# The slots of tiles 7 to 12 turned by transposing DMAs instead of TensorE

## The edit

For tiles 7 and later TensorE no longer transposes the slots. GpSimd copies `xin` into two planes of 16-bit halves (`xin_half`, where `x2_1` lies), ScalarE issues a transposing DMA into `xin_plane` (where the last unit of `mix_h` lies), joins the halves into `xT_raw` (where `xT_l` lies) and rounds them into `xT_h`, and VectorE takes the rest in place. The gathers of layer 3 wait for the last join, as the first ones write `x2_1`. The loops are cut at tile 5, and units 16 and 17 are split behind the slot loop instead of in tile 8. The keys of batch 1 share one semaphore instead of four.

```diff
@@ -35,6 +35,7 @@
 NS_MIN = B * S // P
+FIRST_TURNED = 7
 PER = 2
@@ -220,6 +221,7 @@
         xT_h = sb("xT_h", [P, KD, P], f32r)
+        xT_raw = nc.alloc_sbuf_tensor_at("xT_raw", [P, KD, P], f32, offset=at[0])
         half1 = nc.alloc_sbuf_tensor_at("half1", [P, 2, DM], u16, offset=at[0])
@@ -241,8 +243,10 @@
         r_ol = nc.alloc_sbuf_tensor_at("r_ol", [P, NT, P], fp16, offset=high + 8 * DM * 4)
+        xin_plane = nc.alloc_sbuf_tensor_at("xin_plane", [P, 2 * KD, P], u16, offset=high + (NU - 1) * DM * 4)
         mix_l = sb("mix_l", [P, NU, DM], f32r)
         x2_1 = nc.alloc_sbuf_tensor_at("x2_1", [P, DM], f32, offset=at[0])
+        xin_half = nc.alloc_sbuf_tensor_at("xin_half", [P, 2, DM], u16, offset=at[0])
         at[0] += DM * 4
@@ -318,7 +322,8 @@
         const_in, rconst_in, wg_in = sem("const_in"), sem("rconst_in"), sem("wg_in")
-        kfull_in = [[sem(f"kfull_in{b}{a}") for a in range(PAIRS)] for b in range(B)]
+        kfull_in = [sem(f"kfull_in0{a}") for a in range(PAIRS)]
+        kfull_next = sem("kfull_next")
         q_in = [sem(f"q_in{n}") for n in range(3)]
@@ -359,6 +364,7 @@
         xTf_ready, xTf_taken = sem("xTf_ready"), sem("xTf_taken")
+        slots_split, slots_turned, slots_joined = sem("slots_split"), sem("slots_turned"), sem("slots_joined")
         m1_done, m2_done = sem("m1_done"), sem("m2_done")
@@ -498,12 +504,12 @@
                 for a in range(PAIRS):
-                    sp.dma_start(kfull_sb[b][:, a, :], kfull_d[b, :, a, :]).then_inc(kfull_in[b][a], 16)
+                    sp.dma_start(kfull_sb[b][:, a, :], kfull_d[b, :, a, :]).then_inc(kfull_next if b else kfull_in[a], 16)
 
...
             sp.dma_start(const[:, 0:C_UT], const_d[:, 0:C_UT]).then_inc(const_in, 16)
-            sp.wait_ge(kfull_in[0][1], 16)
+            sp.wait_ge(kfull_in[1], 16)
             load_v(0)
@@ -618,9 +624,11 @@
                     pool.wait_ge(scores_ready, g - 1)
-                if g in (0, TPB):
+                if g == 0:
                     for a in range(PAIRS):
-                        pool.wait_ge(kfull_in[b][a], 16)
+                        pool.wait_ge(kfull_in[a], 16)
+                if g == TPB:
+                    pool.wait_ge(kfull_next, PAIRS * 16)
                 for u in range(2):
@@ -728,10 +736,29 @@
             stored = pool.snap(n3 * 16 + 48)
-            with pool.Fori(4, n3 + 3) as t:
+            def split_slots(t):
+                pool.wait_ge(xin_in, t * 16 + 16)
+                if not isinstance(t, int):
+                    pool.sem_inc(passed_pool, 1)
+                pool.tensor_copy(xin_half[:, :, :], xin[:, :].bitcast(u16).rearrange("p (c h) -> p h c", h=2)).then_inc(slots_split, 1)
+
+            with pool.Fori(4, FIRST_TURNED) as t:
                 pool.wait_ge(xTf_ready, t)
...
                 load_slots(t)
+            pool.wait_ge(xTf_ready, FIRST_TURNED)
+            pool.tensor_copy(slot_now[:, :], slot_list[:, FIRST_TURNED:FIRST_TURNED + 1]).then_inc(now_set, 1)
+            pool.wait_ge(now_set, FIRST_TURNED - 3)
+            load_slots(FIRST_TURNED)
+            split_slots(FIRST_TURNED)
+            with pool.Fori(FIRST_TURNED + 1, n3 + 3) as t:
+                pool.wait_ge(slots_split, t - FIRST_TURNED)
+                pool.sem_inc(passed_pool, 1)
+                load_slots(t)
+                pool.wait_ge(slots_turned, t * 16 - 16 * FIRST_TURNED)
+                pool.sem_inc(passed_pool, 1)
+                split_slots(t)
+            all_joined = pool.snap(n3 + 3)
             def gather(j):
@@ -742,6 +769,8 @@
             pool.wait_ge(y_stored, first_stored)
+            pool.sem_inc(passed_pool, 1)
+            pool.wait_ge(slots_joined, all_joined)
             pool.sem_inc(passed_pool, 1)
@@ -838,6 +867,19 @@
                 act.activation(xT_h[:, :, :], ps[:, B_XTF, :].rearrange("p (a k) -> p a k", k=P), ACT.Copy).then_inc(xTf_h, 1)
+
+            def turn_slots(t):
+                act.wait_ge(slots_split, t - (FIRST_TURNED - 1))
+                act.wait_ge(slots_joined, t)
+                act.sem_inc(passed_act, 1)
+                act.dma_start_transpose(out=xin_plane[:, :, :], in_=xin_half[:, :, :].rearrange("p h c -> p (h c)")).then_inc(slots_turned, 16)
+
+            def xT_round(t):
+                act.wait_ge(slots_turned, t * 16 - 16 * (FIRST_TURNED - 1))
+                act.activation(xT_raw[:, :, :].rearrange("p k n -> p (k n)").bitcast(u16).rearrange("p (k n h) -> p h k n", k=KD, h=2),
+                               xin_plane[:, :, :].rearrange("p (h k) n -> p h k n", h=2), ACT.Copy).then_inc(slots_joined, 1)
+                act.wait_ge(slots_joined, t + 1)
+                act.activation(xT_h[:, :, :], xT_raw[:, :, :], ACT.Copy).then_inc(xTf_h, 1)
 
@@ -895,11 +937,18 @@
 
-            def slot_tile(t, units=False):
+            act.sem_inc(slots_joined, FIRST_TURNED)
+
+            def slot_tile(t, units=False, turned=True):
                 hT_copy(t)
+                if turned:
+                    turn_slots(t + 2)
                 split(t, w2_raw, w2_h, w2_in, w2_hi)
                 relu(t + 1)
-                xT_copy(t + 2)
+                if turned:
+                    xT_round(t + 2)
+                else:
+                    xT_copy(t + 2)
                 split(t + 2, w1_raw, w1_h, w1_in, w1_hi)
@@ -943,15 +992,17 @@
             with act.Fori(2, EARLY) as t:
-                slot_tile(t, units=True)
+                slot_tile(t, units=True, turned=False)
             n3 = act.value_load(table[0:1, N_TILES, 0:1], min_val=NS_MIN - 3, max_val=NS - 3)
...
             act.wait_ge(zeros_in, 32)
-            with act.Fori(EARLY, UNITS) as t:
+            with act.Fori(EARLY, FIRST_TURNED - 2) as t:
+                slot_tile(t, units=True, turned=False)
+            with act.Fori(FIRST_TURNED - 2, UNITS - 1) as t:
                 slot_tile(t, units=True)
...
             w1_last = act.snap(known[1][0] * STEPS + 2 * STEPS)
-            with act.Fori(UNITS, n3 + 1) as t:
+            with act.Fori(UNITS - 1, n3 + 1) as t:
                 slot_tile(t)
@@ -966,6 +1017,8 @@
             turned(1)
+            for n in range((UNITS - 1) * PER, NU):
+                unit(n)
             relu(end)
@@ -1008,7 +1061,10 @@
                 for a in pairs:
-                    dve.wait_ge(kfull_in[b][a], 16)
+                    if b:
+                        dve.wait_ge(kfull_next, PAIRS * 16)
+                    else:
+                        dve.wait_ge(kfull_in[a], 16)
                     dve.tensor_reduce(out=kmax[:, b * PAIRS + a, :],
@@ -1342,10 +1398,17 @@
 
-            def slot_tile(t, units=False):
+            def xT_rest(t):
+                dve.wait_ge(xTf_h, t + 1)
+                dve.tensor_tensor(xT_l[:, :, :], xT_raw[:, :, :], xT_h[:, :, :].bitcast(f32), ALU.subtract).then_inc(xTf_taken, 1)
+
+            def slot_tile(t, units=False, turned=True):
                 hT_copy(t)
                 split(t, w2_raw, w2_h, w2_l, w2_hi, w2_split)
-                xT_copy(t + 2)
+                if turned:
+                    xT_rest(t + 2)
+                else:
+                    xT_copy(t + 2)
                 split(t + 2, w1_raw, w1_h, w1_l, w1_hi, w1_split)
@@ -1409,14 +1472,16 @@
             with dve.Fori(2, EARLY) as t:
-                slot_tile(t, units=True)
+                slot_tile(t, units=True, turned=False)
             chosen()
-            with dve.Fori(EARLY, UNITS) as t:
+            with dve.Fori(EARLY, FIRST_TURNED - 2) as t:
+                slot_tile(t, units=True, turned=False)
+            with dve.Fori(FIRST_TURNED - 2, UNITS - 1) as t:
                 slot_tile(t, units=True)
...
             known = [(place_of(n3 + i), is_new(n3 + i)) for i in (1, 2)]
-            with dve.Fori(UNITS, n3 + 1) as t:
+            with dve.Fori(UNITS - 1, n3 + 1) as t:
                 slot_tile(t)
@@ -1745,10 +1812,11 @@
 
-            def slot_tile(t):
+            def slot_tile(t, turned=True):
                 transpose_h(t)
                 product1(t + 1, place_of(t + 1))
-                transpose_slots(t + 2)
+                if not turned:
+                    transpose_slots(t + 2)
                 product2(t, place_of(t))
@@ -1784,7 +1852,9 @@
 
-            with pe.Fori(2, n3 + 1) as t:
+            with pe.Fori(2, FIRST_TURNED - 2) as t:
+                slot_tile(t, turned=False)
+            with pe.Fori(FIRST_TURNED - 2, n3 + 1) as t:
                 slot_tile(t)
```

## What the kernel has to compute

```
# 1: attention over a window of 16 and block summaries of 32 keys -> x (B, S, 512)
# 2: per token s of batch b
fresh = argmax(x @ w_gate)
e = fresh if s == 0 or sigmoid(x @ w_local) < 0.5 else e of the token before
out[b, s] = softmax(x @ w_gate)[e] * (relu(x @ w1[e]) @ w2[e])       # w1 512x1024, w2 1024x512
# 3: theta = x @ w_theta; y = w_tok_r @ (x cos theta) + w_tok_i @ (x sin theta)
#    u = x + y; out = u + relu(u @ w_ch)
```

## Baseline

| | before |
|---|---|
| median of 3 runs | 412.75 us (412.52 to 413.55) |
| the profiled execution | 413.06 us, span 411.0 us |
| TensorE busy | 398.7 us (97%) |
| VectorE busy | 266.4 us (65%) |
| ScalarE busy | 220.0 us (54%) |
| GpSimd busy | 92.2 us (22%) |
| granted TensorE clock | 1.00 |

### Its profile

How to read it: one execution, slowest core, us unless ns; L and a number is a source line. 1 busy time by engine, 2 the same in 40 slices (tenths; PEclk the granted TensorE clock), 3 DMA queues, 4 the chain that set the end, 5 groups by cost and what they waited for, 6 DMA issues and landing times.

```text
span 411.0 us, 8076 instructions
## 1 busy us (share of the span) xinstructions
PE 398.7 (97%) x2713; PEld 320.0 (78%) x2714; DVE 266.4 (65%) x454; ACT 220.0 (54%) x461; POOL 92.2 (22%) x132
## 2 busy tenths in 40 slices
PE   6899998999999999999999999999999999999996
PEld 2677777467888888888888878888887788888885
DVE  4799898789745436272216497787777877656262
ACT  1688997723737337374318585365545763434150
POOL 1697870121112001111030003810104212000110
PEclk9999999999999999999999999999999999999999
DMA  8996453443989941619140006521105213130042
GB/s 285 413 347 223 159 178 104 132 177 97 378 277 395 370 196 54 226 51 328 55 128 26 2 1 231 153 53 26 26 0 104 69 37 50 51 53 26 26 129 102
DMA packets 36286, 58.95 MB, mean 143 GB/s; under 512 B 20000, under 2 KB 20384, under 8 KB 36000
## 3 DMA queue, kind: packets, MB, share of 16 engines
q1 hardware_dynamic: 32384, 48.59, 35.7%
q0 software_dynamic: 2000, 6.56, 5.5%
q10 hardware_dynamic: 1872, 3.41, 2.2%
HBM read 40.46 MB, written 13.63 MB: 132 GB/s over the span
## 4 chain that ended last, share of the span: by engine, by line
PE 82%; DVE 7%; DMA 4%; ACT 3%; issue 3%; DVEq 1%; POOL 0%; SPq 0%; ACTq 0%; POOLq 0%
PE ps L1678 15%; PE ps L1680 15%; PE ps L1679 15%; PE ps L1825 8%; PE ps L1827 8%; PE ps L1826 8%; PE ps L1702 2%; DMA xin<-xd,slot_list 2%; PE ps L1537 2%; PE ps L1508 2%; DMA kfull<-k_full 2%; PE ps L1518 2%; PE ps L1673 1%; PE ps L1725 1%; DVE s L1024 1%
## 5 line engine op out<-in xcount | busy, mean ns | idle before, releaser
L1825 PE MATMUL ps<-z_h,mix_h 128*128 128x512 f32 x144 | 56.2, 390 | 0.0
L1827 PE MATMUL ps<-z_h,mix_l 128*128 128x512 f32 x144 | 56.0, 389 | 0.0
L1826 PE MATMUL ps<-z_l,mix_h 128*128 128x512 f32 x144 | 56.0, 389 | 0.0
L785 ACT ACTIVATE p<-s,nmax 128x120 f32<-128x120 f32 x96 | 36.5, 385 | 12.8 <-DVE nmax L1030 12.8
L1678 PE MATMUL ps<-w_h,hT_h 128*128 128x512 f32 x104 | 42.0, 404 | 0.4 <-DVE w_l L1163 0.3
L1163 DVE TENSOR_TENSOR w_l<-w_raw,w_h (+1 forms) x32 | 37.5, 1217 | 7.0 <-ACT w_h L836 7.0
L1680 PE MATMUL ps<-w_l,hT_h 128*128 128x512 f32 x104 | 40.7, 391 | 0.0
L1679 PE MATMUL ps<-w_h,hT_l 128*128 128x512 f32 x104 | 40.5, 390 | 0.0
L1678 PE MATMUL ps<-w_h,xT_h 128*128 128x512 f32 x96 | 38.5, 401 | 0.0
L1680 PE MATMUL ps<-w_l,xT_h 128*128 128x512 f32 x96 | 37.5, 390 | 0.0
L1679 PE MATMUL ps<-w_h,xT_l 128*128 128x512 f32 x96 | 37.4, 390 | 0.0
(11 more groups left out here) (276 smaller groups left out, 896.5 us busy)
## 6 DMA issues: line engine op xcount, KB each, us to landing
w_raw<-w SPq DMA_DIRECT2D x32, 512.0 KB, 5.6
mix_raw<-mix SPq DMA_DIRECT2D x6, 768.0 KB, 5.8
kfull<-k_full SPq DMA_DIRECT2D x8, 400.0 KB, 6.6
q_all<-q_t SPq DMA_DIRECT2D x6, 512.0 KB, 7.5
vpad<-v_pad SPq DMA_DIRECT2D x4, 768.0 KB, 8.6
xd<-x_sb SPq DMA_DIRECT2D x12, 256.0 KB, 2.7
ys<-y_sb ACTq DMA_DIRECT2D x12, 256.0 KB, 2.0
out<-o SPq DMA_DIRECT2D x11, 256.0 KB, 2.0
```

The lines of the kernel that those rows point to most:

```text
L785: e = act.activation(p_sb[s][:, n // PAIRS, n % PAIRS, :], s_sb[s][:, n, :], ACT.Exp, bias=nmax[s][:, n:n + 1], accum_out=rsum[s][:, n, 0:1])
L1825: pe.matmul(ps[:, i, :], w_h, zh, start=(jb == 0 and m == 0), stop=False)
L1826: pe.matmul(ps[:, i, :], w_h, zl, start=False, stop=False)
L1827: mm = pe.matmul(ps[:, i, :], w_l, zh, start=False, stop=(jb == TPB - 1 and m == 1))
```

## A guess before measuring

TensorE was taken to set the pace in the slot tiles, so work leaving it is gained unless new waits arise. The sum 412.75 - 2.6 + 1.1 + 0.5 = 411.75 gave a forecast of 411.7 us, between 410.2 and 413.9.

## Timing with the edit

New time over old: 1.0266, so slower.

The changed kernel takes 423.89 us (median of 4 runs, 423.23 to 424.66), the kernel before beside it 412.81 us. The ratio is 1.0266, with a 95% interval of 1.0243 to 1.029: 11.1 us slower. The profiled execution took 423.56 us, with a span of 421.5 us; the span before was 411.0 us.

A forecast was written before the change was run, and what follows sets the result against it.

The forecast's parts named there:

- The transposes that go are worth 0.44 us a tile, 2.6 us in all: TensorE, slot tiles 7 to 12: four slot transposes leave six times, each set worth 0.44 us in the chain of waits.
- The landings, 2.7 us from issue, lie well ahead: Slot tiles: transposing DMAs land 2.7 us after issue, well before they are needed, so no cost was added for them.
- The w2 split of tile 7 comes 1.5 us later, and TensorE waits 1.1 us: Tile 7, a new expert's w2: slack shrinks from 0.8 to 0.4 us, splits come about 1.5 us later; 1.1 us lost.
- About 0.5 us is lost where the second gathered tile is scaled: Tile 10's join delays the last tile's w1 split by 1.4 us, and with it this scaling, which had 1.0 us slack.
- The strongest way to slower is code reached for the first time at tile 5, 414.2 us: First-time code and first transposing DMA hold ScalarE some 3 us more, tile 7's w1 split 1.5 us late; slower: chance 0.18.

## Review

### Why the prediction was wrong

The prediction was 411.7 us (410.2 to 413.9), the measurement 423.9 us. The main cause: the load of w1 for the third new expert (2 MB, issued by SyncE) is released just when ScalarE issues the transposing DMA that turns the slots of tile 8, and both share the DMA engines. That DMA landed after 12.0 us instead of about 3, and TensorE stood still for 6.9 us. With that load alone held back until the DMA had landed, the kernel took 416.5 us: 7.4 of the 11.1 us are this collision. With half of it held the landing was 6.6 us and the one run 417.4 us. ScalarE's own y store, which goes out ahead in the same queue, is not it: the run with the load held has it too.

- **The transposes that go are worth 0.44 us a tile, 2.6 us in all.** Right in kind and nearly in size: undisturbed loops were 0.28 to 0.50 us shorter (12.27 to 11.77 at best). Records of 272 ns overlap, so four of them are not 1.1 us.
- **The landings, 2.7 us from issue, lie well ahead. This is the step that failed.** The 2.7 us came from layer 3, where little other DMA runs (0 to 129 GB/s in the last 14 slices of the page before), and was carried to a stretch in which 2 MB loads run at up to 400 GB/s. The landing is a property of the traffic beside it: 2.8 us alone, 12.0 to 12.9 us beside the whole load. The transposing DMA has about 1056 packets under 512 B; the load's four pieces have 576 packets of far more bytes. The Trainium skill, "DMA: Bandwidth & Descriptors", section "Queues, rings and completion order", says that each DMA engine goes round the queues for which it has work and takes a whole packet from one before it turns to the next. This trace shows the two taking turns only from 169 us on, when both were slow (the load's last two pieces landed after 12.2 and 12.9 us, in the kernel before after 5.7 and 6.5 us). From 165 to 169 us, with the transposing DMA already issued, 225 packets of the load's queue went and none of its own; why, no run here shows.
- **The w2 split of tile 7 comes 1.5 us later, and TensorE waits 1.1 us.** The place is right, the size too small. With the load held the wait was 2.3 us. VectorE began its steps 6.2 us behind the start of the product ahead, 4.2 us before: 2.0 us later, not 1.5. With the issue moved behind the split they still began 1.3 us later, and the wait was 1.1 us, so the issue is only a part; the longer join ahead fits the rest, but was not tested alone. On top, VectorE's first step took 1.75 instead of 1.21 us beside GpSimd's copy. And in that trace the clock fell to half behind the wait, so the loop took 3.7 us more than before, not 1.1 less the 0.4 gained. With half the load held the wait was 2.6 us at full clock and the loop took 2.4 us more than before. The Trainium skill, "GPSIMD Engine Reference", section "Specifications", says that GpSimd's way to SBUF is shared with VectorE, with contention where VectorE's instruction has two inputs from SBUF; the slow step has two such inputs and ran beside GpSimd's copy.
- **About 0.5 us is lost where the second gathered tile is scaled.** Right at that place: counted from the start of the first product of tile 12, the second gathered tile is turned after 6.69 instead of 5.98 us, 0.7 us later, right behind its scaling. But the last two slot tiles lost 1.4 us. The second product of tile 11 follows after 7.65 instead of 6.33 us, so another 0.6 us lies between that turn and this product; the profile names no engine for it, and its cause is open. All of it stayed when the loads of w1 and w2 were both held back. A further 0.7 us lies in layer 3, where there is one wait of 1.0 us for `z_l`; it is there in the changed kernel and in all six variants of it and not before, and its cause was not isolated.
- **The strongest way to slower is code reached for the first time at tile 5, 414.2 us.** It did not happen: the loop of tile 5 took 11.97 us, 0.3 us less than before, and the DMA of tile 7 landed after 2.8 us. The way to slower was one that the sum had not priced.

The wait and the clock do not add up as one might think. The changed kernel ran a stretch at half clock (its loop 2.4 us longer than before). With the gap filled by eight extra matmuls TensorE left it at full clock, and yet the kernel took 424.8 us: TensorE only came earlier to the w2 split and waited 2.6 us there. In two of the four executions of that kernel the mean clock was 1.000, and they took 424.6 and 425.0 us, no less than the others.

So, from the loops of the two traces: about 2.4 us gained (0.4 us a tile) and 0.4 us ahead of tile 5, which was not traced further; lost are 7.1 to the collision, 2.9 to the w2 split of tile 7 or to the low clock that covers it, 1.1 at tile 10, whose transposing DMA ran beside the loads of w2 and w_theta (landing 5.7 us), and 2.1 from the last two slot tiles on. That makes the 10.4 us between the two spans.

### What to carry to other kernels

Price a DMA by its landing in the traffic of the stage where it will run, not where it runs now: look up which loads are released at that moment, and by what. Here a transfer of many small packets ran beside a bulk load of big ones, and issuing it later, behind the w2 split, only moved the collision to another tile (a landing of 6.1 us and a wait of 2.4 us there). So either hold the load (where it has slack, as the w1 load here, needed four loops later) or leave the work on the engine. On an engine that has work of its own to start, count the issue's time against everything that stands behind it in program order. And a gain of 0.44 us a tile on the pacing engine is worth little against one wait: the 6.9 us of one tile outweigh all six.

### What was not expected of the hardware

- A transposing DMA of 256 KB landed in 2.8 us alone, in 6.6 us beside half and in 12.0 to 12.9 us beside all of a 2 MB load. It was issued 0.45 us behind the load's first piece and moved nothing for 4 us, while 225 packets of the load's queue went; then both were slow, with 0.15 MB for the two in 2 us (171 to 173 us). One behind the other would have been less: in the kernel before the load took 8.0 us from its first issue to its last landing, and 2.8 us for the tile make 10.8 us, against 14.4 us for both together (164.34 to 178.78 us). That sum is an estimate from those rows.
- TensorE's granted clock went to 0.50 after a wait of 2.3 us in one place, with matmuls 0.43 us apart for 3.7 us, as it did after 6.9 us in another, for 4.9 us; it stayed at 1.00 where the gap was filled, but also behind a wait of 2.6 us (half the load held) and one of 2.4 us (the issue moved behind the w2 split). So the length of the wait alone does not tell. Among the runs with the loads of w1 and w2 both held, the two with the shortest times (413.3 and 414.1 us) had a mean clock of 0.999 and 1.000, the longest (417.3 us) 0.996: whether it falls varies from run to run.
- VectorE's 128x1024 subtraction took 1.75 instead of 1.21 us while GpSimd's copy of the slots into halves (1.04 us) ran beside it. In all traces taken together three of these steps are slow, 1.59 to 2.06 us, and each ran beside this copy, which once took 1.70 us itself; where the copy fell elsewhere, none is.
